# Batch 1 of the opening mixed on TensorE in column tiles of 64, and small work moved to GpSimd

**Profiler page.** How to read it: one execution, slowest core, us unless ns; L and a number is a source line. 1 busy time by engine, 2 the same in 40 slices (tenths; PEclk the granted TensorE clock), 3 DMA queues, 4 the chain that set the end, 5 groups by cost and what they waited for, 6 DMA issues and landing times.

```text
span 1119.9 us, 22859 instructions
## 1 busy us (share of the span) xinstructions
PE 1114.1 (99%) x9718; PEld 916.0 (82%) x9718; DVE 855.1 (76%) x773; ACT 691.9 (62%) x691; POOL 12.7 (1%) x29
## 2 busy tenths in 40 slices
PE   9999999999999999999999999999999999999998
PEld 6888888888888888888888888888888888888887
DVE  8999878776787778867778777787767877766655
ACT  7878755576655665566654666556656566665554
POOL 4000000000000000000000000000000000000000
PEclk9999999999999999999999999999999999999999
DMA  5022100100000000010000100001000000000000
GB/s 168 22 67 67 30 1 1 30 30 1 1 1 30 29 1 1 1 34 25 1 1 2 57 1 1 1 27 32 1 1 1 1 29 1 1 1 1 29 1 29
DMA packets 13044, 21.30 MB, mean 19 GB/s; under 512 B 1184, under 2 KB 5792, under 8 KB 12960
## 3 DMA queue, kind: packets, MB, share of 16 engines
q1 hardware_dynamic: 12880, 19.99, 5.9%
q0 software_dynamic: 64, 0.00, 0.0%
q10 hardware_dynamic: 16, 0.00, 0.0%
HBM read 13.70 MB, written 6.29 MB: 18 GB/s over the span
## 4 chain that ended last, share of the span: by engine, by line
PE 99%; DVE 1%; ACT 0%; issue 0%; ACTq 0%
PE h L913 31%; PE acc L1006 31%; PE acc_rem L1017 20%; PE h L926 15%; DVE mixed L725 0%; DVE mixed_rem L735 0%; PE acc L1035 0%; PE acc_rem L1038 0%; ACT L538 0%; PE acc L960 0%; PE acc L1096 0%; PE acc_rem L1096 0%; DVE x_lo L836 0%; PE h L1143 0%; ACTq L536 0%
## 5 line engine op out<-in xcount | busy, mean ns | idle before, releaser
L633 DVE SCALAR_TENSOR_TENSOR g<-r,per_row,h 128x1024 f32<-128x1024 f32 x128 | 161.9, 1278 | 94.2 <-ACT r L416 94.2
L439 ACT ACTIVATE g_hi<-g,per_row 128x1024 fp32r<-128x1024 f32 x127 | 146.4, 1153 | 114.3 <-PE acc_rem L1017 105.0
L413 ACT ACTIVATE r<-h,per_row 128x1024 f32<-128x1024 f32 x126 | 136.1, 1113 | 113.5 <-PE h L926 113.1
L416 ACT ACTIVATE r<-h 128x1024 f32<-128x1024 f32 x128 | 127.4, 1025 | 127.0 <-PE h L926 123.5
L913 PE MATMUL h<-x_rem,up_rem_hi 64*128 64x512 f32 x1016 | 197.8, 386 | 0.0
L1006 PE MATMUL acc<-g_lo,dn_hi 64*128 64x512 f32 x1012 | 197.0, 386 | 0.0
L1006 PE MATMUL acc<-g_hi,dn_hi 64*128 64x512 f32 x1012 | 197.0, 386 | 0.0
L1006 PE MATMUL acc<-g_hi,dn_lo 64*128 64x512 f32 x1012 | 197.0, 386 | 0.0
L1017 PE MATMUL acc_rem<-g_hi,dn_rem 64*128 64x512 f32 x1012 | 197.0, 386 | 0.0
L1017 PE MATMUL acc_rem<-g_lo,dn_rem 64*128 64x512 f32 x1012 | 197.0, 386 | 0.0
L657 DVE SCALAR_TENSOR_TENSOR g_lo<-g,per_row,g_hi 128x1024 fp32r<-128x1024 f32 x127 | 162.7, 1281 | 35.0 <-ACT g_hi L439 34.9
(11 more groups left out here) (184 smaller groups left out, 1377.4 us busy)
## 6 DMA issues: line engine op xcount, KB each, us to landing
xraw<-in_x SPq DMA_DIRECT2D x7, 518.0 KB, 4.3
out<-res SPq DMA_DIRECT2D x7, 512.0 KB, 3.2
stage<-in_moe_w_out SPq DMA_DIRECT2D x6, 384.0 KB, 3.4
xraw_rem<-in_x SPq DMA_DIRECT2D x14, 129.5 KB, 4.0
out<-shared SPq DMA_DIRECT2D x7, 256.0 KB, 3.4
stage<-in_moe_w_in SPq DMA_DIRECT2D x6, 256.0 KB, 4.7
stage<-in_moe_w_in SPq DMA_DIRECT2D x2, 512.0 KB, 5.1
xraw<-in_x SPq DMA_DIRECT2D x2, 256.0 KB, 2.8
```

The source lines that it names most:

```text
L413: nc.scalar.activation(r[k][:], h[k][:], ACT.Relu, scale=0.5, bias=half[:, 0:1]).then_inc(r_ready if two else relu_done[k], 1)
L416: nc.scalar.activation(r[k][:], h[k][:], ACT.Relu).then_inc(r_ready, 1)
L439: nc.scalar.activation(dst[:], g[k][:], ACT.Identity, bias=shift[:, 0:1]).then_inc(hi_ready, 1)
L633: nc.vector.scalar_tensor_tensor(g[k][:], r[k][:], scale[:, 0:1], h[k][:], ALU.mult, ALU.mult).then_inc(h_used, 1)
```

**Starting point.**

| | before |
|---|---|
| median of 3 runs | 1122.02 us (1121.99 to 1122.08) |
| profiled execution | 1122.05 us, span 1119.9 us |
| TensorE matmuls (PE) busy | 1114.1 us, 99% |
| TensorE weight loads (PEld) busy | 916.0 us, 82% |
| VectorE (DVE) busy | 855.1 us, 76% |
| ScalarE (ACT) busy | 691.9 us, 62% |
| GpSimd (POOL) busy | 12.7 us, 1% |
| chain that ended last | PE 99%, DVE 1%, ACT 0% |

**Reference program.**

```python
w = np.exp(weight - max(weight)); w = w / (sum(w) + 1e-09)      # [8, 7]
out[b, s, h*24 + c] = sum_k w[h, k] * x_pad[b, s + k, h*24 + c]  # x: 2 x 4096 x 192, 6 zeros ahead
h = x @ w_in                                                     # 192 -> 2048
g = where(h >= 1, h, where(h <= -1, 0, (h + 1)**2 / 4));  y = g @ w_out      # -> 192
r = maximum(y @ w2_in, 0);  g2 = s * r * r + b;  out = g2 @ w2_out
```

**Modification.** Batch 1 of block 0 is mixed on TensorE two taps at a time. The partitions hold 64 channels twice, the second copy shifted by one token, so a matmul over 128 partitions adds two taps for 64 channels, and two of them in column tiles of 64 fill the 128 output partitions. There are four double taps (the eighth tap is zero) and two tiles. The shifted copies come by four loads in place of one, and the taps for them by four more small matmuls ahead of that for the remaining channels. GpSimd adds up the taps of both parts in one row of five steps and takes over the low parts of the weight pieces 0 to 3. ScalarE's high parts stand in another order.

```diff
@@ names
-        diag = shared[:].rearrange("p b t -> p (b t)")[:, 0:TAPS * P].rearrange("p (k c) -> p k c", c=P)
-        ident = shared[:].rearrange("p b t -> p (b t)")[:, TAPS * P:(TAPS + 1) * P]
+        built = shared[:].rearrange("p b t -> p (b t)")
+        stacked = built[:, 0:REM]
+        pair_diag = built[:, REM:9 * REM].rearrange("p (k n c) -> p k n c", n=2, c=REM)
+        two_taps = [g[n][:].rearrange("p b t -> p (b t)")[:, 0:HALO + T] for n in range(2)]
...
+        spread_pair = acc[:, 0, 0:16].rearrange("p (n k) -> p n k", n=2)
@@ SyncE
-                for t in range(B):
-                    sp.dma_start(xraw[:, t, HALO:], x[0:P, t, 0:T]).then_inc(x_first_loaded[t], 16)
+                sp.dma_start(xraw[:, 0, HALO:], x[0:P, 0, 0:T]).then_inc(x_first_loaded[0], 16)
+                for n in range(2):
+                    for later in range(2):
+                        sp.dma_start(two_taps[n][later * REM:(later + 1) * REM, HALO - later:],
+                                     x[n * REM:(n + 1) * REM, 1, 0:T + later]).then_inc(x_first_loaded[1], 16)
@@ GpSimd
+            nc.gpsimd.memset(stacked, 0.0).then_inc(ident_step, 1)
...
+            pool.wait_ge(taps_step, 3)
+            pool.wait_ge(rem_taps_ready, 1)
+            nc.gpsimd.tensor_tensor(three[:], taps[:, :, 0:3], taps[:, :, 3:6], ALU.add).then_inc(sum_step, 1)
...
+            nc.gpsimd.tensor_scalar(tsum[:], tsum[:], 1e-9, None, ALU.add).then_inc(sum_step, 1)
+            for n in range(4):
+                for cols, hi, lo in piece_parts(0, n):
+                    pool.wait_ge(w1_hi_done, parts(0, n + 1))
+                    nc.gpsimd.tensor_tensor(lo, cols, hi.bitcast(F32), ALU.subtract).then_inc(w1_lo_done, 1)
@@ ScalarE
-            act.wait_ge(taps_step, 3)
-            act.wait_ge(ident_step, 2)
-            for k in range(TAPS):
-                if k == 2:
-                    act.wait_ge(rem_taps_spread, 1)
-                    nc.scalar.activation(taps[:, 1, 0:TAPS], spread_rem, ACT.Copy).then_inc(rem_taps_ready, 1)
-                nc.scalar.activation(diag[:, k, :], ident, ACT.Copy, scale=taps[:, 0, k:k + 1]).then_inc(diag_done, 1)
+            act.wait_ge(pair_taps_spread, 1)
+            nc.scalar.activation(pair_taps[:, :, 0:TAPS], spread_pair[:, :, 0:TAPS], ACT.Copy).then_inc(pair_taps_ready, 1)
+            act.wait_ge(rem_taps_spread, 1)
+            nc.scalar.activation(taps[:, 1, 0:TAPS], spread_rem, ACT.Copy).then_inc(rem_taps_ready, 1)
+            act.wait_ge(pair_taps_ready, 1)
+            act.wait_ge(ident_step, 3)
+            for k in range(4):
+                for n in range(2):
+                    nc.scalar.activation(pair_diag[:, k, n, :], stacked, ACT.Copy,
+                                         scale=pair_taps[:, n, 2 * k:2 * k + 1]).then_inc(diag_done, 1)
...
-            for n in range(4):
+            for n in range(2):
                 weights_hi(0, n)
             act.wait_ge(first_mix, TAPS)
             act.wait_ge(sums_ready, 1)
             nc.scalar.activation(X2[0][:, 0, :], mixed[:, 0, :], ACT.Copy,
                                  scale=taps[:, 0, TAPS:TAPS + 1]).then_inc(x_hi_done[0], 1)
-            weights_hi(0, 4)
-            weights_hi(0, 5)
             act.wait_ge(mixed_pe_done, 1)
             nc.scalar.activation(X2[0][:, 1, :], mixed_pe, ACT.Copy,
                                  scale=taps[:, 0, TAPS:TAPS + 1]).then_inc(mixed_pe_hi, 1)
+            for n in range(2, 5):
+                weights_hi(0, n)
             act.wait_ge(first_rem_mix, TAPS - 1)
-            act.wait_ge(sums_ready, 2)
             nc.scalar.activation(X2[2][:, 0, :], mixed_rem[:], ACT.Copy,
                                  scale=taps[:, 1, TAPS:TAPS + 1]).then_inc(x_rem_hi_done[0], 1)
+            weights_hi(0, 5)
             weights_hi(0, 6)
@@ VectorE
             dve.wait_ge(sum_step, 5)
-            nc.vector.reciprocal(taps[:, 0, TAPS:TAPS + 1], tsum[:, 0:1]).then_inc(sums_ready, 1)
-            weights_lo(0, 0)
+            nc.vector.reciprocal(taps[:, :, TAPS], tsum[:]).then_inc(sums_ready, 1)
             mix_first_rem(4)
-            weights_lo(0, 1)
-            mix_first_rem(5)
-            dve.wait_ge(sum_step, 10)
-            nc.vector.reciprocal(taps[:, 1, TAPS:TAPS + 1], tsum[:, 1:2]).then_inc(sums_ready, 1)
             dve.wait_ge(x_hi_done[0], 1)
...
+            mix_first_rem(5)
             mix_first_rem(6)
...
-            weights_lo(0, 2)
-            weights_lo(0, 3)
+            dve.wait_ge(w1_lo_done, lo_count(3))
@@ TensorE
+            for n in range(2):
+                for later in range(2):
+                    last = nc.tensor.matmul(spread_pair[later * REM:(later + 1) * REM, n, 0:TAPS],
+                                            head_of[:, n * REM:(n + 1) * REM], head_taps[:, later:later + TAPS],
+                                            start=True, stop=True)
+            last.then_inc(pair_taps_spread, 1)
...
-            for k in range(TAPS):
-                pe.wait_ge(diag_done, k + 1)
-                last = nc.tensor.matmul(mixed_pe, diag[:, k, :], xraw[:, 1, k:k + T],
-                                        start=(k == 0), stop=(k == TAPS - 1))
+            for k in range(4):
+                for n in range(2):
+                    pe.wait_ge(diag_done, 2 * k + n + 1)
+                    last = nc.tensor.matmul(mixed_pe[n * REM:(n + 1) * REM], pair_diag[:, k, n, :],
+                                            two_taps[n][:, 2 * k:2 * k + T], start=(k == 0), stop=(k == 3))
```

More of the change, by code:

```diff
@@ L56, in sem @@
             return ctx.enter_context(nc.semaphore(name))
-        head_taps = sb("head_taps", [HEADS, TAPS])
+        head_taps = sb("head_taps", [HEADS, TAPS + 1])
         tmax = sb("tmax", [HEADS, 1])
         tsum = sb("tsum", [P, 2])
-        three = sb("three", [P, 3])
+        three = sb("three", [P, 2, 3])
         head_of = sb("head_of", [HEADS, P + 2 * REM])
         taps = sb("taps", [P, 2, 8])
+        pair_taps = sb("pair_taps", [P, 2, 8])
         per_row = sb("per_row", [P, 3])
@@ L68, in build @@
         xraw_rem = sb("xraw_rem", [P, HALO + T])
-        spare = sb("spare", [P, 144])
+        spare = sb("spare", [P, 120])
         up_hi = [sb(f"up_hi{n}", [P, FF], F32R) for n in (1, 2)]
@@ L128, in build @@
         diag_done = sem("diag_done")
+        pair_taps_spread = sem("pair_taps_spread")
+        pair_taps_ready = sem("pair_taps_ready")
+        pair_halo_cleared = sem("pair_halo_cleared")
+        last_tap_cleared = sem("last_tap_cleared")
         mixed_pe_done = sem("mixed_pe_done")
@@ L342, in _ @@
         def _(pool):
+            nc.gpsimd.memset(head_taps[:, TAPS:], 0.0).then_inc(last_tap_cleared, 1)
             nc.gpsimd.memset(head_of[:], 1.0).then_inc(head_of_step, 1)
@@ L354, in _ @@
                     done += 1
[L355 to L358, removed]
+            nc.gpsimd.memset(stacked, 0.0).then_inc(ident_step, 1)
             nc.gpsimd.memset(xraw[:, :, 0:HALO], 0.0).then_inc(halo_cleared, 1)
+            for n in range(2):
+                pool.wait_ge(ident_step, n + 1)
+                nc.gpsimd.affine_select(out=stacked, in_=stacked, compare_op=ALU.not_equal, fill=1.0, base=-n * REM,
+                                        pattern=[[-1, REM]], channel_multiplier=1).then_inc(ident_step, 1)
             nc.gpsimd.memset(xraw_rem[:, 0:HALO], 0.0).then_inc(halo_cleared, 1)
@@ L363, in _ @@
             pool.dma_start(shift[:], b.partition_broadcast(P)).then_inc(scalars_loaded, 16)
[L364 to L375, removed]
+            pool.wait_ge(taps_step, 3)
+            pool.wait_ge(rem_taps_ready, 1)
+            nc.gpsimd.tensor_tensor(three[:], taps[:, :, 0:3], taps[:, :, 3:6], ALU.add).then_inc(sum_step, 1)
+            pool.wait_ge(sum_step, 1)
+            nc.gpsimd.tensor_tensor(tsum[:], three[:, :, 0], three[:, :, 1], ALU.add).then_inc(sum_step, 1)
+            pool.wait_ge(sum_step, 2)
+            nc.gpsimd.tensor_tensor(tsum[:], tsum[:], three[:, :, 2], ALU.add).then_inc(sum_step, 1)
+            pool.wait_ge(sum_step, 3)
+            nc.gpsimd.tensor_tensor(tsum[:], tsum[:], taps[:, :, TAPS - 1], ALU.add).then_inc(sum_step, 1)
+            pool.wait_ge(sum_step, 4)
+            nc.gpsimd.tensor_scalar(tsum[:], tsum[:], 1e-9, None, ALU.add).then_inc(sum_step, 1)
[3 more added lines that the diff above has]
+                    nc.gpsimd.tensor_tensor(lo, cols, hi.bitcast(F32), ALU.subtract).then_inc(w1_lo_done, 1)
             for i, (cols, hi, lo) in enumerate(piece_parts(0, 4)):
-                if i == 0:
-                    pool.wait_ge(w1_lo_done, lo_count(3))
-                else:
+                if i == 1:
                     pool.wait_ge(g_ready, 1)
@@ L812, in _ @@
             nc.vector.memset(warm, 0.5).then_inc(warm_set, 1)
+            for n in range(2):
+                for later in range(2):
+                    nc.vector.memset(two_taps[n][later * REM:(later + 1) * REM, 0:HALO - later],
```

(21 more changed lines are left out.)

**Outcome.** About level: a run takes 0.27% more time than it did.

The kernel takes 1125.33 us after the change (median of 10 runs, 1125.2 to 1125.5) and 1122.08 us before it (10 runs beside them): 3.25 us slower, a ratio of 1.0027 with a 95% interval of 1.0019 to 1.0035. The span grew from 1119.9 to 1123.1 us. TensorE's matmuls are busy for 1113.1 us of it (1114.1 before).

What follows compares the result with a forecast made beforehand. TensorE was taken to bound the kernel, with VectorE's row feeding its first pair; 0.3 to 0.75 us lost less 0.7 won gave 0.4 us faster to about 0.1 slower, perhaps 0.3 more: 1122.1 us, range 1121.0 to 1123.5.

Steps and rivals of the forecast that it cites:

- only the opening counts: Whole kernel: TensorE hardly waits from about 17 us on; a delay of the first pair of up-projections moves everything behind it.
- The mixing on TensorE: Batch 1's mixing: with column tiles side by side, over near 10 us and not what the first pair of up-projections waits for.
- The forecast of 4.4 us: Batch 1's mixing on TensorE: four double taps take about 4/7 of the 7.69 us, some 4.4 us.
- The rival forecast: Column tiles do not overlap: batch 1 mixed near 13.7 us, kernel about 1123.3 us; slower by over 0.2% got chance 0.05.
- ScalarE's diagonals: Opening: diagonals end near 7.4 us, first tap of the remaining channels near 8.1, VectorE stalls for 0.3 to 0.75 us.
- The low parts on GpSimd: Opening: two low parts leave VectorE at 0.33 us each, 0.7 us won with the second reciprocal; GpSimd needs about 0.74 each.
- ScalarE's changed order: End of the opening: the last low part may still wait on it, worth up to 0.3 us more.

**Why the prediction was wrong.**

The prediction was 1122.1 us, with a range of 1121.0 to 1123.5; the kernel took 1125.33. Two costs that it did not name make the difference: a load that comes late, worth 1.2 us by itself, and VectorE steps that GpSimd's low parts hold up, worth 1.8 us.

**Where the loss sits.** It was said that only the opening counts and that a delay of its first pair of up-projections moves all behind it. That held: the second pair starts 3.16 us later (20.39 instead of 17.23 us), and the span is 3.2 us longer.

**The mixing on TensorE.** It was said to be no longer what is waited for, if the column tiles of 64 run side by side. They did: 16 passes took 5.57 us where 14 took 7.69 us, as two passes started together in the time of one before. The forecast of 4.4 us, 4/7 of 7.69, was too low: a pass or pair of passes follows the last every 0.86 us at first and every 0.43 us later, and five of the eight pairs ran at the slow pace, against four of the 14 passes before. The result was there at 11.69 us, and ScalarE took it at 14.22 us. The rival forecast, tiles that do not overlap, did not come. (Its end near 13.7 us doesn't follow from its own terms, 5.5 us and 8/7 of 7.69 us, which give 14.3.)

**ScalarE's diagonals.** The step was that they end near 7.4 us, that tap 0 of the remaining channels lands near 8.1 us, and that VectorE stalls for 0.3 to 0.75 us. The diagonals ended earlier, at 6.85 us. The stall was 1.53 us all the same, because the step left SyncE out. Four loads of the shifted copies, at about 0.6 us of issuing each, stand ahead of the two loads of the remaining channels and push them from 1.78 to 3.85 us; the second landed near 8.2 us. ScalarE sat idle from 6.85 to 8.26 us, and the first VectorE step that needs tap 0 began at 9.08 instead of 7.46 us. This cause was shown by itself: with those two loads alone issued 1.7 us later in the kernel before, that kernel took 1123.32 us instead of 1122.08, and the 1.24 us match the 1.21 us for which VectorE idled.

**The low parts on GpSimd.** The step was that their move frees 0.7 us of VectorE's time and that GpSimd needs 0.74 us for each. This is the step that failed by most, and its error is the larger share of the loss. The time was freed, but VectorE steps with two inputs in SBUF took longer when they started while GpSimd was reading SBUF. Behind three of them the next step came 1.13 us later instead of 0.66, and the last, the low part of the remaining channels for which TensorE waits, took 1.59 instead of 0.75 us. The sum is 3 x 0.47 + 0.84 = 2.25 us lost for about 0.7 won. GpSimd's pieces took 1.05 to 1.17 us each as well. A VectorE step with one input in PSUM kept its 0.74 us beside a running GpSimd instruction.

The 0.84 us have a cause of their own, which the prediction didn't name either. Beside that last step GpSimd made the low part of weight piece 4, its work before the change too. Before, it waited there for VectorE's low parts of pieces 0 to 3 and came 0.75 us after the step had ended (16.59 against 15.84 us); the change removed the wait. With the low parts put back on VectorE, and that wait with them, the changed kernel took 1123.56 instead of 1125.33 us, 1.77 us less. How the 1.77 us divide between the moved pieces and the removed wait, no run shows.

The Trainium skill, SBUF — State Buffer, section Who interferes with whom, states that a VectorE instruction with two inputs in SBUF contends with a GpSimd instruction that reads SBUF, and that one with at most one such input, outside VectorE's two-port modes, does not. The trace of the changed kernel agrees on both: 1.21 and 1.59 us for the former, 0.74 us for the latter. How much a step loses varied: beside GpSimd subtractions of 128x144 that nothing needs, added to the kernel before, three VectorE steps with both inputs in SBUF grew by only 0.1 to 0.2 us and a shorter one not at all, and the kernel took 1122.43 us, not to be told from 1122.08.

**ScalarE's changed order.** Up to 0.3 us more was allowed for it. No wait for ScalarE shows at that place: ahead of the last low part ScalarE itself waited 0.61 us for VectorE's mixing. But the order decides when GpSimd gets the high parts of pieces 2 and 3: ScalarE makes them from 14.79 us on, and so two moved low parts, at 15.28 and 16.32 us, fell beside VectorE's last mixing steps.

**The sum.** By the run with the two loads late and the run with the low parts back on VectorE the late load is worth 1.2 us alone, with up to 1.5 us of idle time in the changed kernel, and the low parts on GpSimd 1.8 us: 3.0 to 3.3 us together, against 3.25 us measured. (The steps say nearly the same of the low parts: 2.25 us lost less 0.7 won are 1.6 us.) A third run leaves little for anything else: the changed kernel with the low parts on VectorE, and with VectorE's steps of batch 0 ahead of those of the remaining channels so that the late load is hardly waited for, took 1122.50 us, level with the kernel before within an interval that leaves room for 1.3 us. The 0.4 us that remain may lie in VectorE steps that need the step just before them and start 0.78 us apart, where two rows in turn ran at 0.66; no run shows it apart, and none has the column tiles alone.

**No gain from the shorter mixing.** VectorE's row of steps, not TensorE's mixing, was what the first pair waited for before: its steps make up the chain from 3.70 to 13.64 us, and the result of the mixing, there at 12.14 us, was taken by ScalarE at 13.00. When the two loads were issued ahead of the copies instead, TensorE's mixing started at 8.3 us and stood in the chain that ended last: 1124.62 us, and 1123.12 us with the low parts on VectorE too. The copies cost four issues at about 0.6 us wherever they stand.

**What to carry to other kernels.**

Where a change adds loads, write down the issue times of SyncE's queue and find whose load they push back, also when the data of the new ones is small. Before moving elementwise work from VectorE to GpSimd, look whether the VectorE steps beside it read two inputs from SBUF and are on the path; here 2.25 us of longer steps came for 0.7 us freed. Look also at what a removed wait had kept apart: 0.84 of the 2.25 us come from GpSimd work that was there before and now runs beside a step it used to follow. A wait put down to "issue" was a load here; the chain names it, and its issue time plus its time to landing gives the end of the wait.

**What was not expected of the hardware.**

The passes of the float32 mixing matmuls follow each other every 0.86 us at first and every 0.43 us later, and the moment of the switch differs between executions whose TensorE work is the same. Weight loads of TensorE in the kernel before:

```profile
6.29 0.34 PEld L1150 LDWEIGHTS h<-xraw,shared 128*128 128x128 f32 x1 [0.52 <-issue]
7.14 0.30 PEld L1150 LDWEIGHTS h<-xraw,shared 128*128 128x128 f32 x1 [0.52 <-issue]
7.68 0.19 PEld L1150 LDWEIGHTS h<-xraw,shared 128*128 128x128 f32 x1 [0.24 <-issue]
8.11 0.19 PEld L1150 LDWEIGHTS h<-xraw,shared 128*128 128x128 f32 x1 [0.24 <-issue]
```

The same lines in the kernel before with the unneeded GpSimd reads, which start TensorE's mixing at the same time:

```profile
8.85 0.34 PEld L1155 LDWEIGHTS h<-xraw,shared 128*128 128x128 f32 x1 [0.52 <-issue]
9.71 0.34 PEld L1155 LDWEIGHTS h<-xraw,shared 128*128 128x128 f32 x1 [0.52 <-issue]
10.46 0.19 PEld L1155 LDWEIGHTS h<-xraw,shared 128*128 128x128 f32 x1 [0.42 <-issue]
10.90 0.19 PEld L1155 LDWEIGHTS h<-xraw,shared 128*128 128x128 f32 x1 [0.24 <-issue]
```

The switch comes near 7.5 us in the one and near 10.3 us in the other, with the mixing begun at 4.45 us in both, and so the mixing took 7.69 us and 9.18 us. The unneeded reads start at 11.42 us, after both switches, and so are not the reason. The granted clock reads 1.00, the level of 2.4 GHz, in every stretch of the opening of the kernel before, on both sides of the switch. It doesn't show what changed, and the cause is left open. What follows is that a mixing on TensorE with little slack can set the end in some executions and not in others: at 9.18 us it stood in the chain that ended last, at 7.69 us it didn't.
